# Gate logits of a tile as row products on VectorE instead of transposes and matmuls on TensorE

**Profile.** The page is one execution under the profiler, slowest core; times in us unless marked ns, Lnnn a source line. Parts: engine busy times, 40 slices in busy tenths (PEclk is TensorE's granted clock), DMA queues, the critical chain, the costliest instruction groups (busy, mean ns, idle before and its releaser), DMA issues.

```text
span 468.6 us, 9988 instructions
## 1 busy us (share of the span) xinstructions
PE 428.2 (91%) x3732; PEld 358.5 (76%) x3732; DVE 289.9 (62%) x681; ACT 219.6 (47%) x327; POOL 52.2 (11%) x70
## 2 busy tenths in 40 slices
PE   2676799999899999999999699999999999999991
PEld 2565688798798988989777478888888888888880
DVE  3567886685687767867695466224822384746951
ACT  2446477535346364462571164225522373837830
POOL 0000000000200101002002111111111210112010
PEclk9959899999999999999999989999999999999997
DMA  8889653699980722802621399112741175665710
GB/s 309 333 318 379 254 167 92 188 406 405 373 317 2 297 108 90 315 0 69 246 112 48 111 408 357 45 45 69 242 161 45 24 230 218 194 225 173 245 30 12
DMA packets 25027, 89.74 MB, mean 192 GB/s; under 512 B 3294, under 2 KB 3422, under 8 KB 24992
## 3 DMA queue, kind: packets, MB, share of 16 engines
q1 hardware_dynamic: 19344, 73.23, 42.9%
q0 software_dynamic: 5360, 16.04, 10.5%
q10 hardware_dynamic: 288, 0.02, 0.0%
HBM read 57.70 MB, written 32.62 MB: 193 GB/s over the span
## 4 chain that ended last, share of the span: by engine, by line
PE 68%; DMA 12%; DVE 11%; issue 4%; ACT 2%; SPq 1%; POOL 0%; POOLq 0%; DVEq 0%; ACTq 0%
PE PS L616 19%; PE PS L633 18%; PE PS L458 9%; PE PS L525 8%; PE PS L508 4%; PE PS L624 3%; DMA RAW<-wmix 2%; PE PS L601 2%; DVE EL L1153 2%; DMA WGB<-wrows 1%; DMA VV<-tiles 1%; DMA QK<-tiles 1%; DVE KK L1003 1%; DMA FL<-AB 1%; DMA STC<-ST 1%
## 5 line engine op out<-in xcount | busy, mean ns | idle before, releaser
L1153 DVE TENSOR_TENSOR EL<-ERAW,EH 128x1024 fp32r<-128x1024 f32 x56 | 66.4, 1218 | 2.8 <-ACT EH L827 2.8
L827 ACT ACTIVATE EH<-ERAW 128x1024 fp32r<-128x1024 f32 x56 | 57.5, 1055 | 15.5 <-PE PS L633 8.8
L1229 DVE TENSOR_TENSOR HL<-PS,HH 128x512 fp32r<-128x512 f32 x32 | 22.0, 690 | 59.9 <-ACT HH L841 59.9
L458 PE MATMUL PS<-XHI,WHI 128*128 128x256 f32 x192 | 55.4, 289 | 0.0
L458 PE MATMUL PS<-XHI,WLO 128*128 128x256 f32 x192 | 53.9, 281 | 0.0
L458 PE MATMUL PS<-XLO,WHI 128*128 128x256 f32 x192 | 53.9, 281 | 0.0
L616 PE MATMUL PS<-EH,XSH 128*128 128x512 f32 x128 | 51.4, 401 | 1.4 <-DVE XSL L1159 1.4
L616 PE MATMUL PS<-EH,XSL 128*128 128x512 f32 x128 | 52.5, 410 | 0.0
L616 PE MATMUL PS<-EL,XSH 128*128 128x512 f32 x128 | 51.4, 402 | 0.0
L633 PE MATMUL PS<-EH,HH 128*128 128x512 f32 x120 | 50.0, 416 | 0.0
L633 PE MATMUL PS<-EL,HH 128*128 128x512 f32 x120 | 47.3, 394 | 0.0
(11 more groups left out here) (161 smaller groups left out, 822.5 us busy)
## 6 DMA issues: line engine op xcount, KB each, us to landing
ERAW<-wexp SPq DMA_DIRECT2D x56, 512.0 KB, 5.7
expert_rows<-ZR SPq DMA_DIRECT2D x6, 4112.0 KB, 16.4
QK<-tiles SPq DMA_DIRECT2D x12, 768.0 KB, 6.6
VV<-tiles SPq DMA_DIRECT2D x12, 520.0 KB, 6.3
RAW<-wmix POOLq DMA_DIRECT2D x10, 512.0 KB, 5.6
XR<-expert_rows POOLq DMA_DIRECT2D x17, 257.0 KB, 2.9
WGB<-wrows SPq DMA_DIRECT2D x9, 256.0 KB, 5.6
CO<-consts SPq DMA_DIRECT2D x1, 340.0 KB, 4.5
```

The source lines that it names most:

```text
L458: last = nc.tensor.matmul(PS[q % 2][:, half * 256:half * 256 + 256], w[:, c:c + P], x[:, k, :], start=n == 0, stop=n == 11)
L827: nc.scalar.activation(expert_part(EH1, EH2, w, c), ERAW[c][:], ACT.Copy).then_inc(ehi_done, 1)
L1153: nc.vector.tensor_tensor(expert_part(EL1, EL2, w, c), ERAW[c][:], expert_part(EH1, EH2, w, c).bitcast(F32), ALU.subtract).then_inc(elo_do ...
L1229: nc.vector.tensor_tensor(HL[:, 4 * part:4 * part + 4, :].rearrange("p k n -> p (k n)"), PS[2 + part][:, :], HH[:, 4 * part:4 * part + 4, ...
```

**Old kernel.**

| | before |
|---|---|
| time, median of 3 runs | 472.59 us (472.36 to 477.89) |
| the profiled execution: its own time | 470.21 us |
| the profiled execution: its span | 468.6 us |
| busy in the span: PE, DVE, ACT, POOL | 91%, 62%, 47%, 11% |
| granted TensorE clock, mean | 0.977 of full speed |
| pair stage, a middle pair (150.5 to 180.3 us): length; PE, DVE, ACT busy | 29.8 us; 29.80, 21.78, 14.82 us |
| pair stage, 87.7 to 120.7 us: length; PE, DVE, ACT busy | 33.0 us; 31.27, 21.13, 14.65 us |
| pair stage, last (210.1 to 247.5 us): length; PE, DVE, ACT busy | 37.4 us; 36.04, 29.76, 18.03 us |

**Computes.**

```python
# channel mix
k = np.maximum(xk @ w_k, 0.0)
v = k * k @ w_v
r = 1.0 / (1.0 + np.exp(-(xr @ w_r)))
x = r * v
# experts
logits = np.einsum('bsd,de->bse', x, w_gate)                                   # 8 columns
local_gate = 1.0 / (1.0 + np.exp(-np.einsum('bsd,de->bse', x, w_local).squeeze(-1)))   # a ninth
...
        e = fresh_e if s == 0 or local_gate[b, s] < 0.5 else prev_e            # fresh_e = argmax
...
        h = np.maximum(x[b, s] @ w1[e], 0.0)
        out[b, s] = p[e] * (h @ w2[e])
```

**Change tried.** The logits of the first tiles of pairs 0 to 4 are now made by VectorE as nine row products each, like those of the second tiles; only the last pair's two tiles still go through TensorE. The transposes, the eviction and the narrow matmuls of the five tiles are gone. The full squares KK are now made by ScalarE, ahead of the high parts, instead of by VectorE. The wait of the relu rows for VectorE's squares becomes a wait for ScalarE's own high parts. With the parity of the tile gone from TensorE's code, its loop takes one pair instead of two.

```diff
             def mix(g, first, last):          # TensorE
...
                 if not first:
                     up(g, 0, False)
-                    logits(2 * g - 2, g - 1, 0, g - 1)
                     up(g, 1, False)
...
                 if last:
-                    x2_transposed(2 * g, g, 2, False)
+                    x2_transposed(2 * g, 0, 2, True)
                     down(g, 1, first, range(12, 18))
-                    logits(2 * g, g, 0, g)
+                    logits(2 * g, 0, 0, g)
                     down(g, 1, first, range(18, 24))
                 else:
                     down(g, 1, first, range(12, 24))
-                    x2_transposed(2 * g, g, 2 if odd else 0, first)
...
             def relu_square(g, q, first):     # ScalarE
                 act.wait_ge(up_done, 4 * g + q + 1)
                 if not (first and q < 2):
-                    act.wait_ge(kk_done, 4 * g + q - 1)
+                    act.wait_ge(khi_done, 4 * g + q - 1)
...
                 nc.scalar.activation(KR[q % 2][:], PS[q % 2][:, :], ACT.Relu).then_inc(relu_done, 1)
...
+                nc.scalar.activation(KK[q][:], KR[q % 2][:], ACT.Square).then_inc(kk_done, 1)
                 nc.scalar.activation(KHI[q][:].rearrange("p a n -> p (a n)"),
                                      KR[q % 2][:], ACT.Square).then_inc(khi_done, 1)
...
             def mix(g, first, last):
                 if not first:
-                    x2_out(g - 1, 0)
                     relu_square(g, 0, False)
...
             def squared(g, q):                # VectorE
                 n = 4 * g + q
-                dve.wait_ge(relu_done, n + 1)
+                dve.wait_ge(kk_done, n + 1)
                 dve.wait_ge(khi_done, n + 1)
-                nc.vector.tensor_tensor(KK[q][:], KR[q % 2][:], KR[q % 2][:], ALU.mult).then_inc(kk_done, 1)
-                dve.wait_ge(kk_done, n + 1)
                 nc.vector.tensor_tensor(KLO[q]..., KK[q][:], KHI[q]..., ALU.subtract).then_inc(klo_done, 1)
...
-            def products(p, part):
-                t = 2 * p + 1
+            def products(t, *experts):
                 dve.wait_ge(wgb_loaded, 16 * (NE + 1))
                 dve.wait_ge(x2_done, t + 1)
-                for e in range(3 * part, 3 * part + 3):
+                for e in experts:
...
                     last = nc.vector.scalar_tensor_tensor(JUNK[n % 2], X2F[:, t % 4, 0:D], 1.0, WGB[e][:], ALU.mult,
                                                           ALU.mult, accum_out=LG[:, t, e:e + 1])
...
                 if not first:
-                    products(p, 0)
+                    products(2 * p, *range(NE + 1))
                     squared(g, 0)
-                    logits_out(2 * p, p)
-                    products(p, 1)
+                    products(2 * p + 1, 0, 1, 2)
                     squared(g, 1)
-                    products(p, 2)
+                    products(2 * p + 1, *range(3, NE + 1))
                 squared(g, 2)
                 ...
                     flags(p)
                 squared(g, 3)
```

More of the change, by code:

```diff
@@ L563, in counts, with mix @@
                                  stop=True).then_inc(count_out, 1)
-            def mix(g, odd, first, last):
+            def mix(g, first, last):
                 if last:
@@ L603, in x_slot @@
                 last.then_inc(xst_done, 1)
[L605 to L609, removed]
+            mix(0, True, False)
+            with pe.Fori(1, NPAIR - 1) as g:
+                mix(g, False, False)
+            mix(NPAIR - 1, False, True)
             def h_passes(w, part, steps):
@@ L654, in _ @@
             h_passes(0, 0, range(3))
-            x2_transposed(NT - 1, NPAIR, 3, False)
+            x2_transposed(NT - 1, 1, 3, False)
             h_passes(0, 0, range(3, 7))
-            logits(NT - 1, NPAIR, 1, NPAIR - 1)
+            logits(NT - 1, 1, 1, NPAIR - 1)
             h_passes(0, 0, range(7, 12)).then_inc(h_done, 1)
@@ L884, in _ @@
                 mix(g, g == 0, g == NPAIR - 1)
-            x2_out(NPAIR - 1, 0)
-            x2_out(NPAIR, 1)
+            x2_out(0, 0)
+            x2_out(1, 1)
             route_exps(NPAIR - 1)
@@ L1038, in _ @@
             dve.sem_inc(logit_evac, 1)
-            def products(p, part):
-                t = 2 * p + 1
+            def products(t, *experts):
                 dve.wait_ge(wgb_loaded, 16 * (NE + 1))
                 dve.wait_ge(x2_done, t + 1)
-                for e in range(3 * part, 3 * part + 3):
-                    n = p * (NE + 1) + e
+                for e in experts:
+                    n = t * (NE + 1) + e
                     if n >= 2:
@@ L1051, in products @@
                     last.then_inc(product_done, 1)
-                if part == 2:
-                    dve.wait_ge(product_done, (p + 1) * (NE + 1))
+                if experts[-1] == NE:
+                    dve.wait_ge(product_done, (t + 1) * (NE + 1))
                     dve.sem_inc(logit_evac, 1)
@@ L1065, in gated @@
                 if g >= 2:
-                    if u == 0:
-                        dve.wait_ge(x2t_done, g - 1)
                     dve.wait_ge(rows_scattered, 32 * (g - 1))
@@ L1220, in mix @@
                 if last:
-                    logits_out(2 * g, g)
+                    logits_out(2 * g, 0)
                 gated(g, 1, first)
@@ L1240, in _ @@
             tail = NPAIR - 1
-            logits_out(NT - 1, NPAIR)
+            logits_out(NT - 1, 1)
             flags(tail)
```

**Estimate beforehand.** The prediction took TensorE to set the pace in the pair stage, busy for all 29.8 us of each middle pair. Terms -3.5 + 3.1 + 2.3 gave about +2 us, so 474.5 us, 8 times in 10 between 469.5 and 479.

**After the run.** The edit cost 0.98% of the run time.

| | before | after |
|---|---|---|
| time, median of 20 runs each | 472.8 us (470.53 to 478.02) | 476.97 us (474.3 to 481.22) |
| ratio to the kernel before, 95% interval | | 1.0098 (1.0073 to 1.0122) |
| the profiled execution: time; span | 470.21; 468.6 us | 479.58; 478.0 us |
| granted TensorE clock, mean of the span | 0.977 | 0.956 |

The change makes the kernel slower by about 1%, 4.6 us by the ratio. Part of that gap comes ahead of the first moved logits.

The account below looks back on a forecast made before the run.

Parts of the forecast that it names:

- the two edges: First period and last pair of the pair stage, forecast to lose 3.1 and 2.3 us.
- The sign: Whole kernel: slightly slower, about +2 us; chance 0.93 within 2%, 0.05 slower by over 2%, 0.02 faster by over 2%.
- the sum: Whole kernel: -3.5 us in middle pairs, +3.1 in the first period, +2.3 in the last pair, about +2 us.
- The middle pairs: Three middle periods: low parts come at 169.1 us as before, TensorE does not wait; 1.15 us gained each, together -3.5 us.
- The first period: VectorE starts products only at 95.44, without idle time; flags come 3.1 us later and all of it reaches the end.
- the forecast's main rival: First period's two small transfers, coming later, meet an emptier queue and absorb the delay: near 470 us; no separate chance given.
- The last pair: First expert's weights load only when products end, 2.5 us later; TensorE's next operand follows from that load: +2.3 us.
- the forecast's own terms: Middle pairs -3.5 us, first period +3.1 us, last pair +2.3 us, together about +2 us.

Follow-up runs that it names:

- the repaired kernel: Changed kernel with the first tiles of pairs 0 and 4 back on TensorE, VectorE's products there in the old order: 466.49 us, ratio 0.9854.

**Why the prediction was right, and what it missed.**

**The main cause.** The change takes 1.3 us of TensorE's work out of each period and gives back more at the two edges of the pair stage, where TensorE waits for a chain that VectorE's products head: to the first ranks (the matmuls that place each token) in the first period, to the load of the first expert's weights in the last pair. Behind each of these waits TensorE's clock is at half. With only the first tiles of pairs 0 and 4 put back on TensorE (and VectorE's products there in their old order), the kernel took 466.49 us, ratio 0.9854 (0.9782 to 0.9926), instead of 476.97 us, ratio 1.0098; by the traces 10.7 us of difference in the pair stage (149.81 against 160.49 us), about 7 of them at the first edge and 3 to 4 at the last.

**The forecast as a whole.** It said slightly slower, within 2%, 474.5 us, between 469.5 and 479. Measured: 476.97 us, slower by 0.98% (0.73 to 1.22%), some 4.6 us where 2 were forecast. The sign and the two edges were right; the sum was less than half of what was measured. That the time still lies in the range owes much to its width: the missing term, 2 to 4 us, is as large as the whole change that was forecast.

**The middle pairs: right.** The forecast was that the low parts of the squares come in time there, so that a period becomes 1.15 us shorter. In the first of them the last low part was done 19.2 us after the ranks and the gate matmuls ended at 20.3 us; the two undisturbed periods went from 59.56 to 56.96 us, 1.30 us each, with TensorE busy throughout at the full clock. The period ahead of these two was to gain as well; it went from 29.90 to 31.55 us instead.

**The first period: right in size, its echo missed.** The forecast was that VectorE has no idle time to fill there, since it starts only when the weight rows have landed, so that the flags (VectorE's, which start the routing) come 3.1 us later and all of it arrives, through two transfers of 5.75 us, at the ranks. (Nine products of 0.61 us less 2.5 us are 3.0 us, not 3.1.) From the first product to the first ranks it took 24.68 us before (95.44 to 120.12) and 28.11 us after (97.85 to 125.96), 3.4 us more; the transfers took 5.61 and 5.74 us and absorbed 0.15 us of the delay, so the forecast's main rival, that they absorb all of it, did not come about. Counted from the last gated rows of the pair in front (the channel mix's output) it is 2.6 us (27.54 to 30.18 us), as the weight rows let VectorE start 0.8 us sooner in this execution (after 2.07 instead of 2.86 us). With the squares moved to ScalarE alone this edge gained: TensorE's wait for the ranks shrank from 1.7 to 0.3 us.

**The last pair: right in size, its echo missed.** The forecast was 2.3 us, by a later load of the first expert's weights. In the kernel before, the load started 11.70 us after the last gated rows of the pair in front (213.69 to 225.39), and in the changed kernel 14.38 us after them (218.58 to 232.96), 2.7 us more. From the ranks to the end of the last gated rows, the last pair took 37.96 us before, 41.80 us in the changed kernel, and 40.31 us in the changed kernel with its waits filled, where the clock stayed whole: 2.35 us more than before, the forecast's number.

**The step that failed: a wait of TensorE was priced at its length.** The sum counted how much later the work arrives, and had no term for what TensorE does afterwards. Its wait for the first ranks grew from 1.7 to 4.3 us, and a wait of 3.0 us came up in the last pair. Behind the first the granted clock was 0.50 from 126 to 132.3 us, the lower of the two levels (1.2 instead of 2.4 GHz), and 12 passes took 5.31 us instead of 2.87; behind the second it was 0.50 from 239 to 245 us, and 36 passes took 10.77 us instead of 8.30. In the kernel before the clock stayed at 1.00 behind its 1.7 us. With 32 passes that compute nothing needed, put into these waits, the clock stayed at 1.00 in both places, and the ratio fell from 1.0098 (1.0073 to 1.0122) to 1.0053 (1.0023 to 1.0083): about 2 us by the times, whose intervals overlap, and 4.2 us by the traces in the two stretches concerned (31.55 to 28.88 and 41.80 to 40.31 us). What is left, 0.5% or 2.5 us, is near the 2 us that the forecast's own terms had summed to. The Trainium skill, TensorE: Matmul & The Clock Gate, section "Loop structure matters more than you think", says that whether the matmuls run at the full clock is decided by the loop nest: a long wait in front of them makes them run cold. The trace agrees, with 0.50 behind the waits of 4.3 and 3.0 us.

**What else it might have been.** VectorE's higher load in every pair: no, the middle pairs gain, with VectorE busy for 74.62 of 85.60 us. ScalarE's squares: no, alone they took 470.2 us, ratio 0.9984 (0.9955 to 1.0012). That a pair was taken out of TensorE's loop for the repair: no; with the same pair taken out and pair 0's first tile back but VectorE's products in the new order, or with TensorE's waits merely filled, the first ranks still came 28.27 and 31.75 us after the last gated rows, against 26.13 us in the repaired kernel. The order of the products matters only once their number has gone down: with pair 4's first tile back on TensorE, but six products left in a row behind the second low part, VectorE idled 3.39 us ahead of the first low part, the last pair took 39.95 us and the kernel 475.77 us; in the repaired kernel the old order brought the last pair to 37.95 us. In the changed kernel itself VectorE idles 0.22 us at most between its first and its last product at either edge, so there it is the number that costs.

**What stays open.** How the loss divides between the delays and the clock is known only roughly: the times give the clock 2 us, the traces up to 4. The profiled executions of kernels with the same instructions differ by up to 3.7 us at the end of the first pair's stage (92.79 to 96.44 us); the clock between 55 and 60 us differs with them (1.00 and 0.50), but what lowers it in one execution and not in another stays open.

**What to carry to other kernels.**

When work moves from the busiest engine to one with idle time, ask at each end of a pipelined loop, and not in its middle, whether that idle time is there: the first round starts late and the last one has a load hanging on its result. A steady gain per round can be kept by moving the work only in the rounds whose slack shows in the trace. And a new wait in front of TensorE of the length seen here (2.5 to 4.3 us) is priced with the passes behind it at half clock, or filled with passes whose results nothing needs, which here brought back about 2 of the 4.6 us.

**What the hardware showed that was not expected.**

- The clock fell behind waits of 4.3 us (0.50 from 126 to 132.3 us) and 3.0 us (0.50 from 239 to 245 us) in the changed kernel, of 3.7 us (0.50 from 124.2 us) in the kernel with pair 4's first tile back and the products in the new order, and of 2.5 us in the kernel with pair 0's first tile back and the products in the new order: in the last it was still 1.00 during the wait and in the first 1.3 us of work behind it, and 0.50 from 126 us. It did not fall behind 1.7 us in the kernel before, nor behind two waits of 1.2 and 1.3 us in the last pair of the kernel with pair 4's first tile back, of which a stretch shows

```profile
235.00:237.00 2.00, 0.66 (x4) 0.42 (x4) 0.00 (x1) 1.97 (x5) 0.00 (x0) 1.00 1.03 377
```

with 0.66 us of TensorE work in 2 us and the full clock.

- At the clock of 0.50 a `down` pass took 0.44 us (5.31 us for 12) against 0.24 us (2.87 for 12). Not all of it reaches the end: of the 2.5 us by which the last pair's 36 passes were slower, 1.5 us showed at the end of the pair, since VectorE had its own work to finish there.
